# Scores of two more head pairs from split halves in a fused attention and SoLU MLP kernel

## The diff under test

Pairs 4 and 5 also take their scores from halves, so four more splits stand in GpSimd's program. The splits of pair 4 are at slots 5 and 7, of pair 5 at 11 and 13. Those of pair 6 move from slots 9 and 11 to 20 and 22, those of pair 7 from 17 and 19 to 24 and 26. The loads follow the split slots. The other lines that use `PLAIN` follow it; `FIRST_BATCH` keeps its value, 28.

```diff
-PLAIN = PAIRS_PER_BATCH
+PLAIN = 4
...
-FIRST_BATCH = NQ * PLAIN + NQ
+FIRST_BATCH = NQ * PAIRS_PER_BATCH + NQ
...
 def split_slot(n):
-    return {PLAIN: 9, PLAIN + 1: 17}.get(n, NQ * (n - 1))
+    return {PLAIN: 5, PLAIN + 1: 11}.get(n, NQ * (n - 1))
```

## The computation

```python
# q, k, v: (4, 12, 448, 64) fp32
scores = matmul(q, k.T) / sqrt(64)
scores = cap * tanh(scores / cap)                     # cap = 30
attn = softmax(scores)                                # 1e-9 added to the sum
attn_out = matmul(attn, v)                            # -> x: (1792, 768)
h = x @ w_in                                          # (1792, 1024)
solu = h * softmax(h)
ln = (solu - mean) / sqrt(var + 1e-6) * g_ln
out = ln @ w_out                                      # (1792, 768)
```

## Baseline

| what | value |
|---|---|
| median time of three runs | 447.3 us |
| profiled execution, its time and its span | 448.46 us, 446.7 us |
| TensorE matmul busy | 427.7 us (96%) |
| VectorE busy | 271.2 us (61%) |
| ScalarE busy | 255.1 us (57%) |
| GpSimd busy | 183.2 us (41%) |
| mean granted TensorE clock | 0.992 of full speed |

### Profiler output for the unedited kernel

One profiled execution on the slowest core, in us unless ns is written; L12 is line 12 of the kernel. 1 busy time (PEld: TensorE's weight loads), 2 busy tenths in 40 slices (PEclk: granted clock), 3 DMA queues, 4 the chain that ended last, 5 costly groups with the idle time before them and its releaser, 6 DMA issues.

```text
span 446.7 us, 6003 instructions
## 1 busy us (share of the span) xinstructions
PE 427.7 (96%) x2152; PEld 318.1 (71%) x2152; DVE 271.2 (61%) x425; ACT 255.1 (57%) x291; POOL 183.2 (41%) x209
## 2 busy tenths in 40 slices
PE   5799988997999999999999999999999999999997
PEld 1333455764776768777787877877877878889997
DVE  6787978968455846556565556565665631554440
ACT  5999876665866666466554656667556611122211
POOL 2086854487553673560735508346080003220000
PEclk9999998998999999999999999999999999999999
DMA  8745541443233322231322313223210001001001
GB/s 260 198 145 172 150 141 58 131 140 101 79 103 105 107 76 61 81 100 38 101 62 81 97 33 101 74 79 101 62 40 18 18 19 37 0 0 37 18 37 53
DMA packets 25758, 36.97 MB, mean 83 GB/s; under 512 B 4224, under 2 KB 23936, under 8 KB 25728
## 3 DMA queue, kind: packets, MB, share of 16 engines
q1 hardware_dynamic: 25440, 36.36, 26.7%
q10 hardware_dynamic: 288, 0.23, 0.2%
HBM read 31.07 MB, written 5.51 MB: 82 GB/s over the span
## 4 chain that ended last, share of the span: by engine, by line
PE 80%; DVE 8%; POOL 4%; issue 4%; ACT 3%; DMA 1%; POOLq 0%; DVEq 0%; ACTq 0%
PE pv_ps L693 14%; PE out_ps L759 7%; PE h_ps L727 7%; PE out_ps L761 7%; PE out_ps L760 7%; PE h_ps L729 6%; PE h_ps L728 6%; PE s_ps L681 6%; PE s_ps L682 6%; PE s_ps L739 3%; DVE tile_sum L524 2%; ACT p L419 2%; PE s_ps L727 2%; PE s_ps L728 2%; PE s_ps L729 2%
## 5 line engine op out<-in xcount | busy, mean ns | idle before, releaser
L419 ACT ACTIVATE p<-s_ps,cap_sb 112x896 f32<-112x896 f32 x96 | 96.4, 1004 | 79.5 <-PE s_ps L682 73.4
L524 DVE TRANSPOSE_TENSOR_REDUCE tile_sum<-p 128x28 f32<-128x896 f32 x96 | 105.1, 1103 | 39.4 <-ACT p L425 39.1
L425 ACT ACTIVATE p<-p,cap_sb 112x896 f32<-112x896 f32 x96 | 109.1, 1137 | 3.0
L693 PE MATMUL pv_ps<-p,v 112*64 112x448 f32 x384 | 78.6, 552 | 1.8 <-issue 1.8
L759 PE MATMUL out_ps<-wout_hi,lnt_lo 128*128 128x384 f32 x176 | 61.3, 348 | 2.5 <-DVE wout_lo L562 2.3
L761 PE MATMUL out_ps<-wout_hi,lnt_hi 128*128 128x384 f32 x176 | 59.5, 338 | 0.0
L760 PE MATMUL out_ps<-wout_lo,lnt_hi 128*128 128x384 f32 x176 | 59.4, 338 | 0.0
L693 PEld LDWEIGHTS pv_ps<-p,v 112*64 112x64 f32 x384 | 26.0, 138 | 45.5 <-issue 44.6
L727 PE MATMUL h_ps<-win_hi,x_lo 128*128 128x512 f32 x132 | 55.5, 420 | 2.5 <-POOL x_lo L366 2.0
L681 PE MATMUL s_ps<-q_mix,k_lo 128*112 128x448 f32 x144 | 53.6, 372 | 1.7 <-ACT p L419 1.5
L356 POOL TENSOR_TENSOR x_lo<-x_ring,x_hi 128x768 fp32r<-128x768 f32 x12 | 22.1, 1842 | 78.4 <-ACT x_hi L433 71.7
(11 more groups left out here) (96 smaller groups left out, 636.2 us busy)
## 6 DMA issues: line engine op xcount, KB each, us to landing
q_raw<-qT SPq DMA_DIRECT2D x72, 112.0 KB, 2.5
k_raw<-kT SPq DMA_DIRECT2D x72, 112.0 KB, 2.6
v<-vP SPq DMA_DIRECT2D x48, 112.0 KB, 2.3
out<-out_rows SPq DMA_DIRECT2D x28, 192.0 KB, 1.9
solu<-w_in SPq DMA_DIRECT2D x6, 512.0 KB, 3.6
out_rows<-w_out SPq DMA_DIRECT2D x8, 384.0 KB, 3.2
x_ring<-qT SPq DMA_DIRECT2D x6, 224.0 KB, 3.8
x_ring<-kT SPq DMA_DIRECT2D x5, 224.0 KB, 4.5
```

The source lines that it names most:

```text
L419: act.activation(p[group % PROBS][0:QT, :, :], score_bank(group)[0:QT, :, 0:S], ACT.Tanh, scale=cap_sb[0:QT, 3:4]).then_inc(tanh_done, 1)
L425: act.activation(rows, rows, ACT.Exp, bias=cap_sb[0:QT, 4:5], scale=cap_sb[0:QT, 1:2]).then_inc(exp_done, 1)
L524: dve.tensor_reduce(tile_sum[:, g, :], p[group % PROBS][:, :, :].rearrange("p e (b j) -> p (e b) j", j=32), AX.X, ALU.add, apply_transpose ...
L693: last = pe.matmul(pv_ps[e * D:(e + 1) * D, 0:S], v[n % 2][:, e, g, :], probs[0:QT, e, :], start=(g == 0), stop=(g == NQ - 1))
```

## Timing with the edit

Slower: a run takes 2.9% more time than it did.

The changed kernel took 461.07 us (median of four runs, 459.63 to 462.5) against 447.49 us before (one run more than the 447.3 us that the prediction goes by): the ratio is 1.0293, with a 95% interval of 1.0265 to 1.0321.

What follows compares the result with a forecast made beforehand. TensorE binds over the whole span, but up to slot 28 the chain of waits through VectorE and GpSimd does. The sum was 447.3 + 10.5 (delay) - 2.5 (won back), about 455.5 us, range 449.5 to 461.

Steps and rivals of the forecast that it cites:

- TensorE does not bind before slot 28: Up to slot 28 the chain of waits runs through VectorE and GpSimd, reaching TensorE at 71.18 us with tile 0's last chunk.
- 1.6 us for eight groups: Split scores in place of plain ones save TensorE 8 x 0.2 = 1.6 us at most, off the path before slot 28.
- the second split of pair 5, at slot 13: In GpSimd's program at slot 13, it delays the next x split and weight chunk by about 1.5 us.
- three splits in a row: Slots 20 to 26: pair 6's second split and both of pair 7 stand on the path, 11 to 13.5 us.
- 4.2 us of idle time: GpSimd idled 4.2 us before x at 69.91 us, set against the three splits' 11 to 13.5 us.
- 2 to 4 us would be won back behind slot 28: Behind slot 28, TensorE's 3.05 us idle in 90 to 120 us and clock under full speed let 2 to 4 us return.
- the delay at slot 28: With the delay at slot 13, slot 28 comes 9 to 12 us later; the sum used 10.5 us.
- The way to the other side: GpSimd splits ahead in idle stretches, slot 28 is not late, 1.6 us kept: 445.7 us; within 1% had chance 0.13.

## Looking back

### Why the prediction was right, and where its sum was off

The main cause is the order of GpSimd's program in slots 20 to 26. The splits of pairs 6 and 7 were put there, the second of each pair behind an x split that itself waits for VectorE, and TensorE's scores at slots 24 and 28 need them. TensorE now waits 9.59 us and 4.55 us for these two splits, 14.14 us, where in the same slots it waited 3.84 us before (1.81 us ahead of the result matmuls of slot 25 and 2.03 us for x at slot 28). With pairs 4 and 5 left in fp32 and only these splits moved, the kernel still took 458.5 us against 448.1 us (ratio 1.0242). With all of the change's work kept and only these splits put into earlier slots, it took 452.1 us (1.0101). So place makes about 10 us of the 13.6 us between the medians; the other 3 to 4 us come with the extra work.

- **That TensorE does not bind before slot 28, and that VectorE and GpSimd do.** Right. Split scores took 0.81 us a group, from 47.35 to 48.16 us, against 0.94 us in fp32. The prediction set 1.6 us for eight groups; start to start it is 8 x 0.13, about 1.0 us. Of this TensorE had 0.26 us in hand when it came to slot 24, since it waits for the other engines anyhow.
- **That the second split of pair 5, at slot 13, costs 1.5 us.** Mis-sized. The next x split came 1.04 us later (42.39 us instead of 41.35 us), and it was given back: at the one after that 0.24 us were left. Before the change GpSimd idled 3.13 us ahead of the first of these x splits, and VectorE's half of the w_in chunk, which in the kernel before took 1.93 us while GpSimd rounded a w_out chunk, took 1.23 us; now that rounding was the longer one (1.99 us instead of 0.92 us).
- **That three splits in a row stand on the path, through VectorE's w_in chunk, the w_out chunk and slot 28.** The size was near (9 to 12 us forecast, 12.87 us measured at the last chunk of tile 0), the path partly wrong, so the nearness is in part luck. The terms as written, 11 to 13.5 us less 4.2 us of idle time plus 1.5 us, add up to 8.3 to 10.8 us; and on the path as measured stand two splits of 3.51 us each and the clock, not three splits of about 4 us. The prediction overlooked that TensorE itself is two slots ahead of VectorE and needs the second split of pair 6 at slot 24; that wait, 9.59 us, was the largest. VectorE's wait for the w_in chunk was real, 3.73 us, but not on the path: with the chunk made first, VectorE waited 6.09 us for ScalarE instead and the kernel took 463.5 us. The first split of pair 7 was not on the path either: the w_out chunk behind it was ready at 73.37 us, and VectorE came for it at 74.34 us.
- **What was left out: the clock.** After the idle 9.59 us TensorE ran at the lower of its two levels, 1.2 GHz: a 448-column matmul took 0.37 us from start to start instead of 0.20 us. The work from the first matmul of slot 24 to the last scores of slot 25 took 4.04 us instead of 2.10 us, and slot 28's scores 1.63 us instead of 0.81 us, together about 2.8 us. The granted clock was 0.52 from 66.5 to 71 us and 0.51 from 82.4 to 88 us; by the longer stretches it was 0.77 in 50 to 70 us (1.00 before) and 0.81 in 70 to 90 us (0.91 before). The Trainium skill, "TensorE: Matmul & The Clock Gate", section "What's actually happening", says that the throttled state is the default and that activity releases it; the trace agrees, with the lower level after each of the two idle stretches.
- **The sum from the rows.** More waiting, 14.14 - 3.84 = 10.3 us; clock 2.8 us; TensorE's small lead -0.26 us: 12.8 us, against 12.87 us measured.
- **That 2 to 4 us would be won back behind slot 28.** This step failed. The forecast of 455.5 us lay 5.6 us below the measured 461.07 us, which is 0.07 us past the upper end of the range (the measured ratio on the 447.3 us that the forecast went by gives 460.4 us, inside it). Of the 5.6 us, 2.5 us is this step, 2.4 us the delay at slot 28 (10.5 us set, 12.87 us measured; the clock that was left out makes 2.8 us), and the rest lies between the profiled execution and the medians. The delay was 12.87 us at 84.05 us, 12.98 us at the result matmuls of slot 33 (103.02 us instead of 90.04 us), and 12.9 us at the end. TensorE's idle time there was not time to spare: its wait of 2.31 us for a w_out half before is 2.29 us after, because VectorE, which it waits for, was late by the same time (that half began at 116.47 us instead of 103.51 us, 12.96 us later).
- **The way to the other side,** GpSimd doing the splits ahead in its idle stretches. GpSimd idled 3.04 us before the x split at 61.76 us and 4.31 us before that at 77.67 us, with the next splits right behind: an engine that works its program in order cannot pass an x split that waits. Even with the splits placed into the earlier idle stretches the kernel lost 1%.

Why 4.0 us stay in the better order is shown for the 2.87 us of its profiled execution. The splits of pair 6 cannot go back to slots 9 and 11: there are two sets of halves, pair 6 takes the one of pair 4, and GpSimd's program waits for pair 4's last scores (`scores_done` in `round_qk`). In that run the last of them began at 46.58 us and the first split of pair 6 at 47.13 us. So splits run right ahead of the x splits of slots 18 and 22. The delay grows in steps: 0.79 us at the x split of slot 18 (51.34 us instead of 50.55 us; 0.47 us of it was there already when VectorE had x ready, at 50.23 us instead of 49.76 us), 0.28 us as VectorE's w_out half of slot 21 took 1.30 us instead of 1.02 us, 0.97 us at the x split of slot 22, and 0.86 us at slot 25, where GpSimd and VectorE hold each other up: with a split at slot 25, VectorE's w_out half took 1.84 us instead of 0.98 us, and the split's own last step 1.73 us instead of 1.14 us. The Trainium skill, "SBUF — State Buffer", section "SBUF: two separate sides", says that the two engines share a port pair that is an exclusive lock, so that whichever of a VectorE instruction with two SBUF inputs and a GpSimd instruction starts first has it to the end. The trace agrees: the two engines' long instructions there end one after another, GpSimd's at 69.99 us, VectorE's at 70.79 us, GpSimd's at 71.79 us. So about 1.3 us come from splits right ahead of an x split, 1.1 us from VectorE's longer halves, and 0.5 us were there when that first x was ready. What makes the further 1.1 us, up to the 4.0 us of the medians, is open.

### What to carry to other kernels

Before work is added to an engine that the profile shows 41% busy, write down for each product who needs it first and what stands ahead of it in that engine's program: here the reader that mattered was TensorE, two slots ahead of VectorE, and not the engine that the chain of waits named. Idle time in front of an instruction that waits for another engine can be used only by work that stands before that instruction. Idle time behind a delay wins nothing back where all the engines were delayed together.

### What the runs showed of the hardware that was not expected

A second cost hangs on each new wait of TensorE: after 9.59 us and 4.55 us of idle time TensorE worked at the lower of its levels from 66.5 to 71 us and from 82.4 to 88 us, which cost 2.8 us up to the last chunk of tile 0 in addition to the waits. The kernel before shows such a stretch from 71.18 us, after its idle 2.03 us, and another one shortly behind the idle 2.31 us that ended at 104.61 us; the changed kernel has this last one too, behind the idle 2.29 us that ended at 117.57 us. And a GpSimd split took 3.51 us (62.94 to 66.45 us) while VectorE only summed or idled, but 4.53 us (52.98 to 57.51 us) when its rounding of k met VectorE's half of a w_in chunk: that one step took 1.54 us instead of 0.57 us.
